# Moving weight pieces and one copy around the first and last chunks of a fused attention and feed-forward kernel

**Profiler page.** How to read it: one execution, slowest core, us unless ns; L and a number is a source line. 1 busy time by engine, 2 the same in 40 slices (tenths; PEclk the granted TensorE clock), 3 DMA queues, 4 the chain that set the end, 5 groups by cost and what they waited for, 6 DMA issues and landing times.

```text
span 1191.0 us, 18509 instructions
## 1 busy us (share of the span) xinstructions
PE 1135.5 (95%) x6648; PEld 1030.4 (87%) x6648; DVE 701.8 (59%) x1471; ACT 558.5 (47%) x1083; POOL 299.8 (25%) x346
## 2 busy tenths in 40 slices
PE   4799999999899999999999998999999999999998
PEld 3667666676689899999999998999999999999997
DVE  5788888888589888878887896322121121211211
ACT  4688887888656444445454555422121121211211
POOL 4788888986500000000000033720000000000000
PEclk9999999999999999999999999999999999999999
DMA  5323423421422000000000022410000000000000
GB/s 141 81 64 90 99 67 91 99 67 47 137 69 64 26 1 1 0 0 0 0 0 0 9 55 70 116 36 27 1 11 16 0 26 0 0 26 0 27 1 27
DMA packets 32044, 47.45 MB, mean 40 GB/s; under 512 B 5872, under 2 KB 15088, under 8 KB 31984
## 3 DMA queue, kind: packets, MB, share of 16 engines
q1 hardware_dynamic: 31504, 46.09, 14.8%
q10 hardware_dynamic: 480, 0.59, 0.2%
HBM read 41.94 MB, written 4.72 MB: 39 GB/s over the span
## 4 chain that ended last, share of the span: by engine, by line
PE 72%; DVE 14%; POOL 7%; issue 5%; ACT 1%; DMA 1%; DVEq 0%; SPq 0%; POOLq 0%; ACTq 0%
PE AB L334 4%; PE OB L402 4%; PE BB L336 4%; PE OB L401 4%; PE AB L335 4%; PE AB L336 4%; PE BB L334 4%; PE BB L335 4%; PE OB L400 4%; PE YB L334 4%; PE HB L334 4%; PE HB L336 4%; PE HB L335 4%; PE YB L336 4%; PE YB L335 4%
## 5 line engine op out<-in xcount | busy, mean ns | idle before, releaser
L886 DVE TENSOR_TENSOR bc<-AB,bc 128x384 f32<-128x384 f32 x72 | 40.1, 557 | 264.7 <-ACT bc L692 264.7
L915 POOL TENSOR_TENSOR W<-stage,W 128x512 fp32r<-128x512 f32 x39 | 54.5, 1414 | 422.6 <-ACT W L482 422.5
L692 ACT ACTIVATE bc<-BB 128x384 f32<-128x384 f32 x72 | 35.3, 490 | 262.6 <-PE BB L336 259.7
L334 PE MATMUL YB<-g_hi,W 128*128 128x384 f32 x384 | 130.2, 339 | 8.5 <-DVE g_lo L806 6.0
L336 PE MATMUL YB<-g_hi,W 128*128 128x384 f32 x384 | 129.8, 338 | 0.0
L335 PE MATMUL YB<-g_lo,W 128*128 128x384 f32 x384 | 129.6, 337 | 0.0
L334 PE MATMUL HB<-x_hi,W 128*128 128x384 f32 x384 | 129.4, 337 | 0.0
L335 PE MATMUL HB<-x_lo,W 128*128 128x384 f32 x384 | 129.2, 336 | 0.0
L336 PE MATMUL HB<-x_hi,W 128*128 128x384 f32 x384 | 129.1, 336 | 0.0
L726 DVE TENSOR_REDUCE nmax<-S 128x1 f32<-128x576 f32 x144 | 108.4, 753 | 31.0 <-PE S L225 17.4
L231 PE MATMUL S<-k_hi,q_t 128*128 128x288 f32 x256 | 87.4, 355 | 37.0 <-DVE prob L748 25.1
(11 more groups left out here) (86 smaller groups left out, 2693.0 us busy)
## 6 DMA issues: line engine op xcount, KB each, us to landing
stage<-w SPq DMA_DIRECT2D x68, 256.0 KB, 2.7
qk_raw<-qkT SPq DMA_DIRECT2D x32, 288.0 KB, 4.0
v_sb<-v SPq DMA_DIRECT2D x16, 320.0 KB, 2.9
out<-xT SPq DMA_DIRECT2D x18, 256.0 KB, 2.6
qk_raw<-qkT SPq DMA_DIRECT2D x30, 144.0 KB, 3.4
qk_raw<-qkT SPq DMA_DIRECT2D x30, 128.0 KB, 3.9
qk_raw<-qkT SPq DMA_DIRECT2D x30, 16.0 KB, 3.6
qk_raw<-qkT ACTq DMA_DIRECT2D x2, 144.0 KB, 5.5
```

The costliest lines, as they stand in the source:

```text
L334: pe.matmul(o, w_hi, m_hi, start=first, stop=False)
L915: pool.tensor_tensor(w_slot(at, 1), stage[stage_of[q]][:], w_slot(at, 0).bitcast(f32), ALU.subtract).then_inc(s_wlo, 1)
```

**Starting point.**

- median of three runs: 1192.49 us
- time of the profiled execution: 1193.29 us
- span of the profiled execution: 1191.0 us
- TensorE (PE) busy: 1135.5 us, 95%
- VectorE (DVE) busy: 701.8 us, 59%
- ScalarE (ACT) busy: 558.5 us, 47%
- GpSimd (POOL) busy: 299.8 us, 25%
- mean granted TensorE clock: 0.998

**Task.**

```python
def _attn_ref(q, k, v, tau):
    scores = scale * np.matmul(q, k.transpose(0, 1, 3, 2))
    thresh = np.max(scores, axis=-1, keepdims=True) - tau
    scores = np.where(scores >= thresh, scores, -1000000000.0)
    scores = scores - np.max(scores, axis=-1, keepdims=True)
    attn = np.exp(scores)
    attn = attn / (np.sum(attn, axis=-1, keepdims=True) + 1e-09)
    return np.matmul(attn, v)

def _moe_ref(x, w_in, w_out):            # 512 -> 2048 -> 512
    h = x @ w_in
    sp = np.where(h > 20.0, h, np.log1p(np.exp(np.minimum(h, 20.0))))
    return (h * np.tanh(sp)) @ w_out

def _moe2_ref(x, w_a, w_b, w_out):       # 512 -> 1536 -> 512
    return ((x @ w_a) * (x @ w_b)) @ w_out
```

**Patch.** ScalarE and VectorE convert pieces 16 to 19 ahead of block 0 as well; pieces 20 and 21, and then 22, follow inside block 0, and pieces 23 to 31 in blocks 1 to 9, where before pieces 16 to 31 went one to a block. On ScalarE the last `x_out` now stands behind block 0's logarithm and exponential and block 1's exponential of h. In the last chunk six pieces of the second stage are converted, in blocks 4, 6, ... 14, where before twelve were, in blocks 4 to 15; the second stage's first chunk converts the other 30, in its blocks 0 to 9 (before 24, in blocks 0 to 7).

```diff
--- before.py
+++ after.py
@@ -136,7 +136,7 @@
         stage_of = [q % (4 if q < FEW else 2) for q in range(NW1 + NW2)]
         ORDER1 = [0, 2, 4, 6] + [n for f in range(4, NF1) for n in (2 * (f - 4) + 1, 2 * f)] + [2 * f + 1 for f in range(NF1 - 4, NF1)]
         PLACE1 = [ORDER1.index(n) for n in range(NW1)]
-        BY_POOL, AHEAD1, AHEAD2 = 3, 16, 12
+        BY_POOL, AHEAD1, AHEAD2 = 3, 22, 6
 
         def x_chunk(c):
 
@@ -633,9 +633,8 @@
                 weight_hi(7 + i)
             for i in range(7, GROUPS):
                 evacuate(p, i)
-            for q in range(14, AHEAD1):
+            for q in range(14, 20):
                 weight_hi(q)
-            x_out(p)
 
             def g_hi_of(F, f, first):
                 act.wait_ge(s_g, F + 2)
@@ -663,10 +662,15 @@
                         g_hi_of(F, f, first)
                         if not last:
                             exp_h(F + 1, 0)
+                    if f == 0 and first:
+                        x_out(PAIRS - 1)
+                        for q in range(20, AHEAD1):
+                            weight_hi(q)
                     if first:
-                        weight_hi(AHEAD1 + f)
-                    if last and f >= NF1 - AHEAD2:
-                        weight_hi(NW1 + f - NF1 + AHEAD2)
+                        if AHEAD1 + f < NW1:
+                            weight_hi(AHEAD1 + f)
+                    if last and f >= NF1 - 2 * AHEAD2 and f % 2 == 0:
+                        weight_hi(NW1 + (f - NF1) // 2 + AHEAD2)
                     if f == NF1 - 2:
                         x_hi_of(0 if last else c + 1)
 
@@ -849,7 +853,10 @@
                     if f < NF1 - 1:
                         hn_of(F + 1, f + 1)
                     g_lo_of(F, f)
-                    if first:
+                    if first and f == 0:
+                        for q in range(20, AHEAD1):
+                            weight_lo(q)
+                    if first and AHEAD1 + f < NW1:
                         weight_lo(AHEAD1 + f)
                     if f == NF1 - 2:
                         x_lo_of(0 if last else c + 1, c + 1)
@@ -870,7 +877,7 @@
             guard_u(0)
             n_of(0, 0)
             hn_of(0, 0)
-            for q in range(11, AHEAD1):
+            for q in range(11, 20):
                 weight_lo(q)
             ff1_chunk(0, True, False)
             with dve.Fori(1, NCH - 1) as c:
```

**Forecast.** TensorE was taken to bound both feed-forward stages, about 4.16 us per block of 24 matmuls. 1192.5 - 4.2 (last chunk) - 0.9 (first chunk) = 1187.4 us, raised to 1187.8 for late staging; range 1185.3 to 1191.2.

**After the run.** About level: a run takes 0.48% less time than it did.

| | before | after |
|---|---|---|
| median | 1193.46 us (1191.83 to 1197.68, 7 runs) | 1187.93 us (1186.67 to 1189.78, 7 runs) |
| time of the profiled execution | 1193.29 us | 1189.78 us |
| span of the profiled execution | 1191.0 us | 1187.5 us |
| TensorE's waits in the first chunk | 5.3 us in 3 | 4.8 us in 1 |
| TensorE's waits in the last chunk | 3.1 us in 2 | 0.5 us in 1 |

The ratio is 0.9952 with a 95% interval of 0.9938 to 0.9965: 0.5% faster. The profiled execution of after is the slowest of its seven, so the traces show 3.5 us where the medians show 5.5.

The account below looks back on a forecast made before the run.

Parts of the forecast that it names:

- The last chunk gains 4.2 us: Last chunk: VectorE averages about 3.85 us a block and keeps ahead; TensorE's 3.1 us wait and most half clock go.
- The 0.5 us that block 14's piece was forecast to leave: End of the last chunk: block 14 still has a piece, which may keep about 0.5 us.
- The half-clock stretch behind those waits goes with them: Last chunk: most of the half-clock stretch following the 3.1 us waits, 1.6 us, should go.
- The 2.4 us at the first chunk's end go: First chunk's end: the last pieces are converted by block 9, so TensorE's 2.4 us wait for their low halves goes.
- Block 0 starts no sooner, because pieces 18 and 19 wait for staging: First chunk: staging tiles free near 326 us, pieces land about 2.7 us later; block 0's logarithm near 329.8 us, as before.
- g_lo of block 0 comes 0.7 us later, and TensorE waits 0.8 us again ahead of block 1's products: a net gain of 0.9 us in the first chunk: First chunk: copy and pieces delay g_lo about 0.7 us, block 1 makes TensorE wait about 0.8; net gain 0.9 us.
- The total, 1187.8 us: Whole kernel: the sum gave 1187.4 us; leaning slightly higher for late staging, 1187.8 us.
- 0.4 us on top of its sum for late staging: Whole kernel: the expected time was put at 1187.8 instead of the summed 1187.4 us, as staging may come late.
- The strongest way to the other side: Late staging tile ahead of block 0, half clock there, and TensorE waiting for the second stage's later pieces: about 1194 us.

**Why the prediction was right in its total and wrong in one term.**

The main cause of the measured 0.5% is the last chunk. In each block that converts a piece of the second stage, GpSimd's subtraction (1.4 to 1.6 us) holds one VectorE operation for 1.65 instead of 0.55 us. With twelve such blocks in a row VectorE needed 4.4 us a block, without a gap, against TensorE's 4.16, and TensorE waited 3.1 us at the chunk's end and then ran a stretch at half clock. With six pieces in every second block it waits 0.5 us and keeps the full clock. Made alone, this part took 1188.61 us against 1193.33 (ratio 0.9957), the whole change 1187.93 against 1193.46 (0.9952).

The traces of all kernels say the same. In them the last chunk's part is the six pieces in every second block instead of twelve, the first chunk's part pieces 16 to 22 converted ahead of or inside block 0 and the copy out of XO moved behind block 0's softplus. The first stretch below runs from the start of the attention's last group of products to ScalarE's x_hi in the second chunk, the second from there to VectorE's first product of the second stage, which takes in the last chunk; each is from one execution.

| kernel | clock at block 0 | first stretch | second stretch |
|---|---|---|---|
| before | full | 128.74 us | 282.60 us |
| the last chunk's part alone | full | 128.78 us | 278.13 us |
| the first chunk's part alone | half | 128.88 us | 282.61 us |
| the whole change | half | 129.52 us | 278.10 us |
| the whole change, but piece 20 alone in block 0 | half | 128.72 us | 278.11 us |
| the whole change, but the copy out of XO ahead of block 0 | full | 127.33 us | 278.11 us |
| pieces 16 and 17 alone ahead of block 0, copy behind | full | 124.00 us | 278.11 us |
| pieces 16 and 17 alone ahead of block 0, copy ahead | full | 126.45 us | 278.11 us |

The second stretch is 4.5 us shorter in every kernel with six pieces in the last chunk and in no other. The first stretch goes by the waits at block 0 and by TensorE's clock there.

- **The last chunk gains 4.2 us.** Right, and slightly small: 4.5 us between landmarks, and 4.7 us by the times of the part made alone. The 0.5 us that block 14's piece was forecast to leave is there, 0.47 us. The Trainium skill's page "SBUF — State Buffer", section "Who interferes with whom", says that a VectorE instruction with two SBUF inputs contends with a GpSimd instruction that reads SBUF, and that such contention is an exclusive lock; by that rule, the trace agrees: the held operation reads SBUF for both inputs, and with GpSimd's subtraction started first it ended 0.41 us after it.
- **The half-clock stretch behind those waits goes with them.** Right: the window from 728 to 732 us shows 1.00 with the waits gone, and the part made alone shows the same.
- **The 2.4 us at the first chunk's end go.** Right: no such wait is left after.
- **Block 0 starts no sooner, because pieces 18 and 19 wait for staging.** Right: its logarithm started at 330.08 us against 329.80 before, behind a staging wait of 1.99 us.
- **g_lo of block 0 comes 0.7 us later, and TensorE waits 0.8 us again ahead of block 1's products: a net gain of 0.9 us in the first chunk.** This is the term that went wrong in the profiled execution, which lost 0.78 us there (128.74 to 129.52 us). The forecast had 0.4 us on top of its sum for late staging, and nothing for a half clock at block 0, which it kept for its other side alone. Piece 22 landed late, and ScalarE, in program order, waited 1.21 us for it: with the 0.7 us that were forecast and 0.17 us lost in the attention that accounts for the 2.07 us by which block 0's products started later. And those products ran at half clock, 3.97 instead of 2.16 us. The half clock is the larger of the two: with piece 22 in time but the clock at half, in the first chunk's part made alone, the stretch was 0.14 us longer than before, and with piece 22 in time and the clock full, in the whole change with the copy ahead of block 0, it was 1.41 us shorter; there the second wait was 0.69 us, as forecast. By the times, the part made alone had a ratio of 0.9992 (0.998 to 1.0004), which leaves its sign open.
- **The total, 1187.8 us.** Measured 1187.93, and so close partly by luck: the forecast went from 1192.5 us and took off 4.7, measured were 1193.46 us and 5.5. Not every execution was like the profiled one, the slowest of seven. Three, the median among them, had a mean granted clock of 0.999 and took 1186.67 to 1187.93 us; the profiled one and another had 0.997 and took 1189.78 and 1189.26 us. The trace with the copy ahead has 0.999 as well and shows no half clock at block 0. So the median may well be an execution in which the first chunk did gain about the forecast amount (5.5 less 4.5 leaves 1.0 us); no trace of such an execution of this kernel shows it.
- **The strongest way to the other side: a late staging tile and a half-clock stretch at block 0, and waits for the second stage's later pieces, 1194 us.** The first two came in the profiled execution, the tile inside block 0 and not ahead of it, and cost the first chunk its gain; TensorE showed no wait in the second stage.

Moving the copy brought nothing in the whole change that the times can tell, as its undoing alone showed (1187.42 us, the same ratio 0.9952). It has worth only without the staging waits: with just pieces 16 and 17 ahead of block 0 the kernel took 1183.88 us with the copy behind the softplus and 1186.02 us with it ahead. The first of these, 4.1 us below the whole change, shows what the choice of 22 pieces cost: block 0's softplus could have started near 327 us, and was kept until 330 us by ScalarE's wait for two staging tiles.

Still open is when exactly the half clock comes: waits ahead of block 0 of 2.92 us (in the kernel before, in the one with the last chunk's part alone and in the one with pieces 16 and 17 and the copy ahead) and of 3.51 us kept the full clock, and waits of 3.06, 3.42 and 4.83 us did not.

**What to carry to other kernels.**

An engine that works through its instructions in order (here ScalarE) should meet a conversion only once its staging tile has landed: count the tiles that are free at that moment, and put the rest behind the work that the bottleneck waits for. Where GpSimd and VectorE share a stretch, price the held VectorE operation as well, and spread the pieces, here over every second block, so that VectorE's mean (3.9 us without its waits, after) stays below TensorE's block (4.16 us). When a wait of some 3 us falls on TensorE, enter a half-clock stretch in the sum (1.8 us for block 0's twelve products here) with a chance of its own.

**What the hardware showed that was not expected.**

- The half-clock stretch is not a fixed function of the wait: 3.51 us passed at full clock, 3.06 us did not. In the three traces that show the stretch at block 0 the granted clock was full up to 333.5 us and half from 334.0 us: TensorE had fallen idle at 331.5 to 331.7 us and still waited; in the trace with 3.51 us it stayed full from 331.2 us, where TensorE fell idle, to the wait's end at 334.7 us, a longer idle than the others had behind them when the clock fell. So the length of the wait alone does not decide it. The four executions of the kernel with piece 20 alone in block 0 came as 1186.0 and 1186.2 us (mean clock 1.000) and 1188.9 and 1188.8 us (0.996). The Trainium skill's page "TensorE: Matmul & The Clock Gate", section "What's actually happening", says that the number of slow matmuls of one and the same kernel varies between its runs; that agrees with the two pairs.
- The loads into the staging tiles took 2.6 to 4.2 us from issue to landing between 324 and 342 us after, where they followed each other closely, against 2.6 to 2.8 us before, where a piece was loaded in each block; the same piece 22 was late by 1.21 us in one execution of the whole change and in time in the traces of the first chunk's part alone and of the whole change with the copy ahead.
